# Attention keys stored per query tile, one run of keys for each score matmul, and every third copy of the transposed weights moved to VectorE

## The edit

The host writes out the 96 keys of each tile as one run, so keys that two tiles share are stored twice: 9 x 96 columns for each head, where there were 608 and 32 repeated. A batch of keys has 3456 columns in each of 128 partitions after, 2560 before. SBUF holds three such buffers instead of four, and batch 3 takes that of batch 0. An odd tile's scores take 16 matmuls instead of 32. The copy of the transposed weights of steps 2, 5, 8, ... is made by VectorE, between its maxima and its normalisation, with a semaphore of its own.

```diff
-FIRST_Q, FIRST_K, FIRST_V = FIRST_TILES * QT, FIRST_TILES * QT + WINDOW, 2
-KEYS = SEQ + WINDOW
+FIRST_Q, FIRST_K, FIRST_V = FIRST_TILES * QT, FIRST_TILES * KT, 2
+K_BUFS = 3
+COPIED_EVERY = 3
...
 def at_key(t, h):
-    first = t < FIRST_TILES
-    base = h * FIRST_K if first else HPK * FIRST_K + h * (KEYS + WINDOW - FIRST_K) - FIRST_TILES * QT
-    if t % 2 == 0:
-        return [slice(base + QT * t, base + QT * t + KT)]
-    after = base + QT * t + QT + WINDOW
-    return [slice(after, after + WINDOW), slice(base + QT * t, base + QT * t + QT)]
+    at = h * FIRST_K + KT * t if t < FIRST_TILES else HPK * FIRST_K + (h * (NT - FIRST_TILES) + t - FIRST_TILES) * KT
+    return slice(at, at + KT)
+
+def copied_on_dve(s):
+    return s % COPIED_EVERY == COPIED_EVERY - 1
+
+def copies_until(s, on_dve):
+    return sum(copied_on_dve(i) == on_dve for i in range(s + 1))
...
-            k_sb = [sb(att, f"k_sb{i}", [P, HPK * (KEYS + WINDOW)]) for i in range(BATCH)]
+            k_sb = [sb(att, f"k_sb{i}", [P, HPK * NT * KT]) for i in range(K_BUFS)]
...
-                sp.dma_start(k_sb[b][:], kT[b]).then_inc(qk_in[b], 16)
+                sp.dma_start(k_sb[b % K_BUFS][:], kT[b]).then_inc(qk_in[b], 16)
...
             def copy_pT(s):                     # ScalarE
+                if copied_on_dve(s):
+                    return
...
-                a.activation(pT_sb[rows, s % 2], T_ps[s % 2][rows], ACT.Copy).then_inc(pT_copied, 1)
+                a.activation(pT_sb[rows, s % 2], T_ps[s % 2][rows], ACT.Copy).then_inc(pT_copied_act, 1)
...
+            def copy_pT(s):                     # VectorE
+                if not copied_on_dve(s):
+                    return
+                dve.wait_ge(pT_done, CREDIT + s + 1)
+                dve.wait_ge(o_done, CREDIT + s + 1 - 2)
+                rows = slice(0, KT if ORDER[s][1] % 2 == 0 else P)
+                v_.tensor_copy(pT_sb[rows, s % 2], T_ps[s % 2][rows]).then_inc(pT_copied_dve, 1)
-            attention([(4, denominators), (0, maxima_first), (4, invert), (0, maxima_last), (4, normalise)])
+            attention([(4, denominators), (0, maxima_first), (4, invert), (0, maxima_last), (2, copy_pT), (4, normalise)])
...
-                            at = 0
-                            for keys in at_key(t, h):
-                                n = keys.stop - keys.start
-                                i = mm(S_ps[s % 2][row][QT * kind:QT * kind + QT, slot, at:at + n], q_sb[b][rows, at_query(t, h)],
-                                       k_sb[b][rows, keys], start=True, stop=True)
-                                at += n
+                            i = mm(S_ps[s % 2][row][QT * kind:QT * kind + QT, slot, 0:KT], q_sb[b][rows, at_query(t, h)],
+                                   k_sb[b % K_BUFS][rows, at_key(t, h)], start=True, stop=True)
...
             def transpose_p(s):
-                pe.wait_ge(pT_copied, CREDIT + s + 1 - 2)
+                if s >= 2:
+                    weights_copied(s - 2)
...
             def values(s):
-                pe.wait_ge(pT_copied, CREDIT + s + 1)
+                weights_copied(s)
```

More of the change, by code:

```diff
@@ L370, in build_program @@
         pT_done = sem("pT_done")
-        pT_copied = sem("pT_copied")
+        pT_copied_act = sem("pT_copied_act")
+        pT_copied_dve = sem("pT_copied_dve")
         o_done = sem("o_done")
@@ L814, in _ @@
             act.sem_inc(exp_done, CREDIT)
-            act.sem_inc(pT_copied, CREDIT)
             a.preload_act_table(ACT.Exp)
@@ L1398, in scores, with weights_copied @@
                             rows, h = slice(HD * row, HD * row + HD), kind * PAIRED + slot
-                            at = 0
-                            for keys in at_key(t, h):
-                                n = keys.stop - keys.start
-                                i = mm(S_ps[s % 2][row][QT * kind:QT * kind + QT, slot, at:at + n], q_sb[b][rows, at_query(t, h)],
-                                       k_sb[b][rows, keys], start=True, stop=True)
-                                at += n
+                            i = mm(S_ps[s % 2][row][QT * kind:QT * kind + QT, slot, 0:KT], q_sb[b][rows, at_query(t, h)],
+                                   k_sb[b % K_BUFS][rows, at_key(t, h)], start=True, stop=True)
                 i.then_inc(scores_ready, 1)
+            def weights_copied(s):
+                on_dve = copied_on_dve(s)
+                pe.wait_ge(pT_copied_dve if on_dve else pT_copied_act, copies_until(s, on_dve))
             def transpose_p(s):
                 pe.wait_ge(exp_done, CREDIT + s + 1)
-                pe.wait_ge(pT_copied, CREDIT + s + 1 - 2)
+                if s >= 2:
+                    weights_copied(s - 2)
                 if s == 1:
@@ L1731, in quarters, with rows_of, in_two, tiles_of_keys @@
         return np.take(parts, [1, 0, 2, 3], axis=axis + 1).reshape(x.shape)
-    def columns(x, pad, split, again):
-        x = by_kind(x).reshape(BATCH, KINDS, 2, PAIRED, SEQ, HD).transpose(0, 2, 5, 1, 3, 4).reshape(BATCH, P, HPK, SEQ)
-        if pad:
-            x = quarters(np.pad(x, ((0, 0), (0, 0), (0, 0), (pad, pad))), 3)[..., 0:KEYS]
-        return np.concatenate([x[..., 0:split].reshape(BATCH, P, -1), x[..., split - again:].reshape(BATCH, P, -1)], axis=2)
+    def rows_of(x):
+        return by_kind(x).reshape(BATCH, KINDS, 2, PAIRED, SEQ, HD).transpose(0, 2, 5, 1, 3, 4).reshape(BATCH, P, HPK, SEQ)
+    def in_two(x, split):
+        return np.concatenate([x[:, :, :, 0:split].reshape(BATCH, P, -1), x[:, :, :, split:].reshape(BATCH, P, -1)], axis=2)
+    def tiles_of_keys(x):
+        x = np.pad(rows_of(x), ((0, 0), (0, 0), (0, 0), (WINDOW, 0)))
+        order = [np.concatenate([np.arange(QT * t + WINDOW * n, QT * t + WINDOW * (n + 1)) for n in ((1, 0, 2), (2, 0, 1))[t % 2]])
+                 for t in range(NT)]
+        return np.stack([x[..., at] for at in order], axis=3)
     def blocks(x):
@@ L1755 @@
     arrays = {
-        "qT": columns(q, 0, FIRST_Q, 0), "kT": columns(k, WINDOW, FIRST_K, WINDOW),
+        "qT": in_two(rows_of(q), FIRST_Q), "kT": in_two(tiles_of_keys(k), FIRST_TILES),
         "v": blocks(v),
```

## The program it belongs to

```python
# attention, B, H, S, D = 4, 8, 576, 64
rel = pos[:, None] - pos[None, :]
mask_plain = (rel >= 0) & (rel < 32)                       # heads 0 to 3
mask_dil = (rel >= 0) & (rel < 128) & (rel % 4 == 0)       # heads 4 to 7
scores = np.where(masks, q @ k.T / sqrt(D), -1e9)
x = softmax(scores) @ v                                    # to (2304, 512)
# first mixture: the tokens with x @ w_skip > 0 go to one of 8 experts
h = np.maximum(xc[mask] @ w1[e], 0.0)                      # 512 -> 1024
out = xc + gate_w * (h @ w2[e])
# gated layer of all tokens, 512 -> 1536 -> 512
return (sigmoid(x @ w_gate) * (x @ w_val)) @ w_out
```

## The kernel as it stood

| | before |
|---|---|
| median of three runs | 724.13 us |
| profiled execution | 718.8 us |
| its span | 717.1 us |
| busy: TensorE (PE) | 688.6 us, 96% |
| busy: VectorE (DVE) | 443.5 us, 62% |
| busy: ScalarE (ACT) | 317.5 us, 44% |
| busy: GpSimd (POOL) | 343.0 us, 48% |
| DMA, all queues | 93.17 MB, mean 130 GB/s |

### One profiled run, no edit

One profiled execution on the slowest core, in us unless ns is written; L12 is line 12 of the kernel. 1 busy time (PEld: TensorE's weight loads), 2 busy tenths in 40 slices (PEclk: granted clock), 3 DMA queues, 4 the chain that ended last, 5 costly groups with the idle time before them and its releaser, 6 DMA issues. The chain is left out here.

```text
span 717.1 us, 14592 instructions
## 1 busy us (share of the span) xinstructions
PE 688.6 (96%) x5116; PEld 620.1 (86%) x5117; DVE 443.5 (62%) x964; ACT 317.5 (44%) x589; POOL 343.0 (48%) x360
## 2 busy tenths in 40 slices
PE   5999988999999997999999999999999999999997
PEld 4878678999999887898989988989899989999996
DVE  6767656654354566855556797555657975666551
ACT  4889642333133343534343455344343654333333
POOL 5545213432222333355464976464649774645531
PEclk9999986999999999999999999999999999999999
DMA  8985793875466807001010134010101031101002
GB/s 350 325 298 178 246 395 108 296 301 207 147 225 242 318 10 244 31 29 59 30 60 30 60 118 147 30 60 30 59 31 59 31 136 41 59 30 60 30 0 89
DMA packets 41273, 93.17 MB, mean 130 GB/s; under 512 B 5732, under 2 KB 14948, under 8 KB 40064
## 3 DMA queue, kind: packets, MB, share of 16 engines
q1 hardware_dynamic: 38272, 84.97, 34.2%
q0 software_dynamic: 2944, 7.45, 3.1%
HBM read 82.72 MB, written 12.32 MB: 133 GB/s over the span
## 5 line engine op out<-in xcount | busy, mean ns | idle before, releaser
L1606 PE MATMUL prod<-xs_hi,ab_hi 128*128 128x384 f32 x490 | 167.8, 342 | 3.4 <-DVE sig L1365 1.9
L1607 PE MATMUL prod<-xs_hi,ab_lo 128*128 128x384 f32 x490 | 165.6, 338 | 0.0
L1611 PE MATMUL prod<-xs_lo,ab_hi 128*128 128x384 f32 x490 | 126.1, 338 | 0.0
L799 POOL TENSOR_TENSOR w<-u,p_sb 128x384 f32<-128x384 f32 x35 | 35.4, 1011 | 160.6 <-issue 152.7
L1606 PEld LDWEIGHTS prod<-xs_hi,ab_hi 128*128 128x128 f32 x490 | 92.2, 188 | 20.1 <-ACT xs L934 5.1
L1607 PEld LDWEIGHTS prod<-xs_hi,ab_lo 128*128 128x128 f32 x490 | 92.0, 188 | 8.8
L1611 PEld LDWEIGHTS prod<-xs_lo,ab_hi 128*128 128x128 f32 x490 | 89.1, 188 | 0.0
L1635 PE MATMUL out_ps<-o_hi,h_lo 128*128 128x512 f32 x216 | 85.7, 397 | 0.0
L1634 PE MATMUL out_ps<-o_lo,h_hi 128*128 128x512 f32 x216 | 85.6, 396 | 0.0
L1633 PE MATMUL out_ps<-o_hi,h_hi 128*128 128x512 f32 x216 | 85.4, 395 | 0.0
L1575 PEld LDWEIGHTS H_ps<-xgT,w_sb 128*128 128x128 f32 x704 | 80.2, 192 | 1.7 <-DVE xgT L1207 0.9
(11 more groups left out here) (233 smaller groups left out, 1359.8 us busy)
## 6 DMA issues: line engine op xcount, KB each, us to landing
w_sb<-w_dram SPq DMA_DIRECT2D x32, 512.0 KB, 6.1
w_raw<-w_dram SPq DMA_DIRECT2D x32, 512.0 KB, 7.3
ab<-gv_dram SPq DMA_DIRECT2D x36, 384.0 KB, 3.0
ab<-gv_dram SPq DMA_DIRECT2D x36, 128.0 KB, 3.1
xb<-x_rows SPq DMA_DIRECT2D x18, 256.0 KB, 4.3
out_dram<-o_sb SPq DMA_DIRECT2D x18, 256.0 KB, 2.1
k_sb<-kT_dram SPq DMA_DIRECT2D x3, 1280.0 KB, 8.3
v_raw<-v_dram SPq DMA_DIRECT2D x3, 1280.0 KB, 9.5
```

What stands on the lines that cost most here:

```text
L799: g_.tensor_tensor(w5[:], u2[:], p5_sb[:], ALU.add).then_inc(w5_ready, 1)
L1606: mm(dst[:, 0:HB], ab_hi[at][:, w, c], xs_hi[:, x - 1, c], start=(c == 0), stop=False)
L1607: mm(dst[:, 0:HB], ab_lo[at][:, w, c], xs_hi[:, x - 1, c], start=False, stop=False)
L1611: last = mm(dst[:, 0:HB], ab_hi[at][:, w, c], xs_lo[:, x - 1, c], start=False, stop=(c == 1))
```

## Measured

New time over old: 0.9954, so close to no change.

The changed kernel took 721.61 us, the median of 20 runs (717.49 to 724.68), against 726.07 us for 20 runs of the kernel before (722.14 to 735.69). The ratio is 0.9954, with the interval 0.9931 to 0.9976: 0.5% faster, 3.3 us, with 1.7 to 5.0 us as the interval.

What follows compares the result with a forecast made beforehand. Attention was taken as bound by TensorE's own instruction stream from about 17 to 75 us. Shorter odd steps (-2.9 us) and later keys (+1.1 us) summed to -1.8 us: 722.3 us, range 718.5 to 725.5.

Steps and rivals of the forecast that it cites:

- the step that the forecast named: Attention, TensorE's stream: odd tiles' steps cost what even ones do, 0.2 us less each, 14 steps, 2.9 us less.
- The price of the bytes: Attention's fourth step: 0.46 MB more of keys loaded ahead make its scores start 1.1 us later.
- room for ScalarE: Attention steps: handing over each third copy takes 0.2 us a step from ScalarE.
- VectorE's mean: Attention steps: VectorE works about 1.35 us of a step; with the copies its mean stays under 1.6 us.
- The sum: Whole kernel: -2.9 + 1.1 = -1.8 us, passed on unchanged by routing, experts and gated layer.
- ScalarE and the copies: Attention steps: ScalarE would become the limit at 1.68 us; handing over each third copy relieves it.
- VectorE's copy: Attention, each copy moved to VectorE: estimated at 0.65 us, from 0.42 us for half the width.
- The strongest way to the other side: Attention: batches 1 and 2's keys late, two waits of 1 to 2 us; VectorE's late maxima eat the rest; 726 us.

## Afterwards

### Why the prediction was right, and which terms were off

**Main cause: half the score matmuls of the odd tiles.** In the steady stretch TensorE issues attention's work almost without a gap, so what its stream no longer holds comes off the step. With the new layout and one matmul for each run an odd step takes 1.68 us, where it took 1.89. With the same layout, loads and buffers, but the odd tiles' runs multiplied in two pieces, the odd step went back to 1.89 us. That is shown in the traces. The median went from 721.06 to 724.39 us with it, and by 3.9 us (+- 0.8) when brought to one granted clock (by a slope of 0.63 us for each us of (1 - mean clock) x span, fitted over 133 runs). But the two kernels ran on different chips, and their uncorrected ratios to the kernel before on their own chip, 0.9966 (0.9929 to 1.0004) and 0.997 (0.9935 to 1.0005), do not differ. So the step rests on firm ground and its share of the whole time on the correction for the clock. This was the step that the forecast named, and it held.

Thirty-two matmuls of 32 and 64 columns took 0.69 us, 22 ns each; sixteen of 96 columns took 0.49 us, 31 ns each. A matmul with half the columns is not half as dear. The Trainium skill, "TensorE: Matmul & The Clock Gate", section "Back-to-back issue gap", says the same in kind: matmuls of 1 to 64 columns all cost about the same, some 25 ns. The trace agrees that small ones hardly get cheaper; its 22 ns lies below that figure.

**The size of that term was a little low.** The forecast took 14 odd steps at 0.2 us, 2.9 us, and left two of the first steps out because keys are waited for there. For the second step that is right: its saving only lengthens the wait for keys behind it. But the fourth step's scores, which start the moment the keys land, lie on the path: until the transposes behind them began, they took 0.85 us after (12.70 to 13.55) and 1.13 before (11.21 to 12.34). So the term is 14 x 0.2 + 0.3 = 3.1 us. From the fourth step's scores to the last ones the profiled executions of the two kernels differ by 3.3 us once the steps with pauses are brought to 1.68 us.

**The price of the bytes.** The forecast had the fourth step 1.1 us later. Three traces with the old keys put it at 11.21, 11.75 and 10.85 us, four with the larger ones at 12.70, 11.68, 11.93 and 12.34: 0.9 us between the means, with a spread of 1 us within each group. The term was of the right size in the traces. In the times it does not show: the larger keys with the old number of matmuls were 0.5 us faster than the kernel before, with an error of 0.7. Why is open.

**A cost that the forecast left out.** It counted the copies given to VectorE as room for ScalarE, and set only VectorE's mean against them. When no scores are left the steps are 1.2 us long, VectorE no longer keeps up, and the last values wait 0.58 us for a normalisation that stands behind a copy. From the last scores to the routing it took 5.34 and 5.35 us in the two traces of the whole change, and 5.34 with the copies moved alone; with all copies on ScalarE it took 4.82 us before and 4.83 with the new layout.

**The sum.** -1.8 us was forecast; -3.3 us was measured (-1.7 to -5.0), and -2.9 +- 0.6 at equal clock on another chip. The terms as the traces have them give -3.1 + 0.9 + 0.5 = -1.7, so the forecast sum was near theirs partly because what it had too small and what it left out cancel. Some 1.2 to 1.6 us of the measured gain are in no term. That is within the wide interval of the first figure and twice the error of the second. The bytes' 0.9 us, which the times do not show, or fewer pauses of TensorE with 514 instructions less may be part of it; no run separates that.

**ScalarE and the copies.** The forecast said that ScalarE would become the limit at 1.68 us. With every copy on ScalarE the steps were also 1.68 to 1.70 us: it keeps up, and the room was not needed. With the copies moved and the old keys nothing was gained (ratio 1.0021, 0.9985 to 1.0058). VectorE's copy was put at 0.65 us and took 0.68. Whether the kernel is faster without the moved copies is not settled by the times, 721.0 +- 0.6 against 721.8 +- 0.4 us; the 0.5 us at the end of attention speak for it.

**The strongest way to the other side did not come.** It had the keys of batches 1 and 2 late. TensorE waited for keys twice, before the first step and before the fourth, and never after.

**Why the traces seem to contradict the times.** The profiled execution after the change was 4.4 us longer. Up to 120 us it was 0.2 us ahead; then the granted clock stayed at its lower level, 1.2 GHz, for about 4 us longer, and fell to it again between 260 and 300 us. The reader who takes one trace of each kernel sees a loss. Even the end of attention, 77.18 us before and 77.01 after, hides the gain: pauses of TensorE took 2.6 us of it after and 1.5 before, the keys came 1.5 us later, and the last steps lost 0.5 us. A second trace of the kernel before ended attention at 78.57, the new layout alone at 74.09.

### What to carry to other kernels

Where TensorE's own stream is the limit, lay the operand out so that one matmul covers what two did, even if bytes are stored twice; count every step in which the stream follows directly on a wait, not only the steady ones. An engine that just keeps up needs no relief, and work moved off it can turn up in the last, shorter steps, so test the two halves of such a change apart. A gain of 3 us in 720 can't be read from one trace of each kernel: compare stages, and compare many runs beside their granted clocks.

### What the runs showed of the hardware

**The granted clock moves the whole time.** Runs of the changed kernel alone had mean clocks from 0.979 to 0.988 and times from 717.49 to 724.68 us; time and (1 - mean clock) x span were correlated at 0.79. In the profiled one the clock fell to its lower level at about 103.7 us, while TensorE stood 2.1 us without work, waiting for VectorE until 105.2 us. Where it came back differed by 4 us between two executions whose work up to there lay within 0.2 us.

**TensorE pauses in the middle of a group of matmuls.** Such pauses were 0.2 to 2.6 us long and were waits for nothing that the program names. Counted in weight loads that the trace has before them, thirteen in seven traces lie at 465, 593, 714 to 718, 838 to 842, 967 or 968, 1342 and 1467: multiples of about 125 apart, whichever kernel it is. With the key layout alone TensorE was held up at 465 and 838 too. The pages of the kernels before and after, section on DMA queues (packets, MB, share), hold a queue of instructions:

```profile
q8 instruction: 35, 0.57, 0.3%
```

```profile
q8 instruction: 33, 0.54, 0.3%
```

That is 16 KB for each packet, and two fewer with 514 instructions less. Around the pause at 47.12 us of the kernel before the data queue had 98.0% of the engines' time, and one such packet passed (the view of DMA for 43 to 48 us):

```profile
q1 hardware_dynamic: 590, 1.91, 98.0%
q8 instruction: 1, 0.02, 1.2%
```

The reading is that TensorE ran out of instructions whose block came late behind data. It is argued from places and sizes, not shown: no run changed the traffic and nothing else, such a packet passes every 5 us or so with or without a pause, and the pause of 2.59 us fell in a window (54 to 57 us) with the data queue at 65%. The Trainium skill, "Runtime: NRT & Kernel Launch", section "Instruction fetch mechanics", says that instructions come by DMA in blocks of 16 KiB, 256 instructions, and that this is mostly hidden. Size and distance agree (125 weight loads with their matmuls are 250 instructions, and some waits come on top). If the reading is right, it was not always hidden here.

**A pause can cost twice its length.** Behind four of the pauses (1.18, 1.38, 1.53 and 2.59 us) the granted clock fell from 1.00 to 0.50 for about 3 us, and in that time the scores of 96 columns took 0.85 us from their start to the next group instead of 0.49. The pause of 1.53 us cost 3.1 us in all. Behind others as long (1.22, 1.26, 1.31 and 2.01 us) it stayed at 1.00, so the length alone does not decide it. In the first 18 us of every trace the matmuls have the slower pace too (the fourth step's sixteen took 0.92 us), though the windows give 1.00 there; for that stretch the rows and the clock of the windows do not agree.
